# Routing products moved between the products of the first expert tile, rounded small sums, and the probability table written before the next weights are asked for

## The diff under test

Where routing products are issued, which are rounded, and when the probabilities are stored.

The products that sum the table of the first 12 groups (`slots_pre`) leave the last MLP step and are issued in three parts between the products of the first expert tile; both parts of the table now accumulate in one PSUM bank. The operands of the small sums (ranks, counts, carries) become float32r copies. Counts and the second tile's index are issued before the tile's last product. `keep_clock` adds two times three products whose result nobody reads, around the transposes of the first tile. VectorE makes the tile tables before it splits the second tile's rows, and copies the probabilities out before it waits for the second tile's product; TensorE transposes them halfway through that product. SyncE waits for the store of the probabilities before it asks for the next experts' weights. The second tile's output (in another bank) no longer waits for the first tile's scaling.

```diff
@@ -186,14 +186,18 @@
...
-        carry = place("x", "carry", [1, NG + 1])
+        carry = place("x", "carry", [1, NG + 2], R32)
...
-        onehot_pre = r3("onehot_pre", NE, NPRE)
-        incl_pre = r3("incl_pre", NE, NPRE)
-        onehot_fin = r3("onehot_fin", NE, NFIN)
-        incl_fin = r3("incl_fin", NE, NFIN)
+        onehot_pre = place("x", "onehot_pre", [G, NE, NPRE], R32)
+        incl_pre = place("x", "incl_pre", [G, NE, NPRE], R32)
+        onehot_fin = place("x", "onehot_fin", [G, NE, NFIN], R32)
+        incl_fin = place("x", "incl_fin", [G, NE, NFIN], R32)
         cnt_pre = place("x", "cnt_pre", [P, NE])
+        ones_r = place("x", "ones_r", [G, P], R32)
+        behind_r = place("x", "behind_r", [G, G], R32)
+        base_pre_r = place("x", "base_pre_r", [1, NE, NPRE], R32)
+        base_fin_r = place("x", "base_fin_r", [1, NE, NFIN], R32)
...
-        tab_pre = place("x", "tab_pre", [P, KEYS])
+        tab_1 = place("x", "tab_1", [P, 1])
...
@@ -479,6 +483,7 @@
 
             sp.wait_ge(exps_known, 1)
             sp.wait_ge(y_stored, 16 * NSTEP)
+            sp.wait_ge(p_stored, 16)
             used = nc.sync.value_load(used_tab[0:1, 0:1], min_val=1, max_val=NE)
             for j in range(1, NE):
                 with sp.If(used > j):
...
@@ -802,9 +807,9 @@
 
                 pe.wait_ge(pre_dve, 5)
                 dst = ps[0:G, 2, 0:NE * NPRE]
-                mm(dst, ones_g[:, :], flat(incl_pre), start=True, stop=False)
-                mm(dst, behind[:, :], flat(onehot_pre), start=False, stop=False)
-                mm(dst, ones_g[0:1, :], flat(base_pre), start=False, stop=True).then_inc(pre_pe, 1)
+                mm(dst, ones_r[:, :], flat(incl_pre), start=True, stop=False)
+                mm(dst, behind_r[:, :], flat(onehot_pre), start=False, stop=False)
+                mm(dst, ones_r[0:1, :], flat(base_pre_r), start=False, stop=True).then_inc(pre_pe, 1)
...
@@ -813,26 +818,23 @@
                     last = mm(ps[:, 1, 0:2], one_b_pre[:, g, :], val_0[:, g, :], start=(g == 0), stop=(g == NPRE - 1))
                 last.then_inc(pre_pe, 1)
 
-            def slots_pre():
-
-                pe.wait_ge(pre_dve, 8)
-                pe.wait_ge(rexp_done, DC * NSTEP)
-                for g in range(NPRE):
-                    last = mm(ps[:, 3, 0:KEYS], one_b_pre[:, g, :], val_pre[:, g, :], start=(g == 0), stop=(g == NPRE - 1))
-                last.then_inc(pre_pe, 1)
+            def slots_pre(gs):
+
+                for g in gs:
+                    mm(ps[:, 6, 0:KEYS], one_b_pre[:, g, :], val_pre[:, g, :], start=(g == 0), stop=False)
 
             def between(s, d, f):
...
@@ -880,7 +882,6 @@
                     if s == NSTEP - 1 and d == 1:
                         pe.wait_ge(slot_0, 1)
                     if s == NSTEP - 1 and d == 2:
-                        slots_pre()
                         tile_x(0, 0)
...
@@ -928,45 +929,52 @@
                 pe.wait_ge(ht_done, 2 * t + half + 1)
                 if half == 0:
                     pe.wait_ge(we_split, 8 * j + 8)
-                    wait(pe, o_scaled, t)
+                    if not isinstance(t, int) or t > 1:
+                        pe.wait_ge(o_scaled, t)
                 for f in range(half * FC // 2, (half + 1) * FC // 2):
                     last = product(ps[:, bank, :], hT_hi[:, f, :], hT_lo[:, f, :],
                                    we_hi[1][:, bass.ds(slot + f * DM, DM)], we_lo[1][:, bass.ds(third + f * DM, DM)], f, FC)
                 last.then_inc((o_half, o_done)[half], 1)
 
-            ranks, counts = ps[0:G, 6, 0:NE * NFIN], ps[:, 6, 64:64 + NE]
+            ranks, counts, slot_of_1 = ps[0:G, 3, 0:NE * NFIN], ps[:, 3, 64:64 + NE], ps[:, 4, 0:2]
 
             def rank_base():
 
-                pe.wait_ge(ytok_done, 3 * NSTEP)
-                mm(ranks, ones_g[:, :], incl_pre[:, :, NPRE - 1:NPRE].to_broadcast([G, NE, NFIN]), start=True, stop=False)
-                mm(ranks, ones_g[0:1, :], flat(base_fin), start=False, stop=False)
+                mm(ranks, ones_r[:, :], incl_pre[:, :, NPRE - 1:NPRE].to_broadcast([G, NE, NFIN]), start=True, stop=False)
+                mm(ranks, ones_r[0:1, :], flat(base_fin_r), start=False, stop=False)
 
             def rank_fin():
 
                 pe.wait_ge(rt_dve, 4)
-                mm(ranks, behind[:, :], flat(onehot_fin), start=False, stop=False)
-                mm(ranks, ones_g[:, :], flat(incl_fin), start=False, stop=True).then_inc(rt_pe, 1)
+                mm(ranks, behind_r[:, :], flat(onehot_fin), start=False, stop=False)
+                mm(ranks, ones_r[:, :], flat(incl_fin), start=False, stop=True).then_inc(rt_pe, 1)
 
             def count_fin():
 
                 pe.wait_ge(ranks_read, 1)
-                mm(counts, ones_g[:, :], incl_pre[:, :, NPRE - 1], start=True, stop=False)
-                mm(counts, ones_g[:, :], incl_fin[:, :, NFIN - 1], start=False, stop=True)
+                mm(counts, ones_r[:, :], incl_pre[:, :, NPRE - 1], start=True, stop=False)
+                mm(counts, ones_r[:, :], incl_fin[:, :, NFIN - 1], start=False, stop=True).then_inc(rt_pe, 1)
 
             def slot_1_fin():
 
                 pe.wait_ge(rt_dve, 5)
                 for g in range(NFIN):
-                    last = mm(ps[:, 6, P:P + 2], one_b_fin[:, g, :], val_1[:, g, :], start=(g == 0), stop=(g == NFIN - 1))
+                    last = mm(slot_of_1, one_b_fin[:, g, :], val_1[:, g, :], start=(g == 0), stop=(g == NFIN - 1))
                 last.then_inc(rt_pe, 1)
 
             def slots_fin():
 
                 pe.wait_ge(rt_dve, 6)
                 for g in range(NFIN):
-                    last = mm(ps[:, 6, 2 * P:2 * P + KEYS], one_b_fin[:, g, :], val_fin[:, g, :], start=(g == 0), stop=(g == NFIN - 1))
+                    last = mm(ps[:, 6, 0:KEYS], one_b_fin[:, g, :], val_fin[:, g, :], start=False, stop=(g == NFIN - 1))
                 last.then_inc(rt_pe, 1)
+
+            wide_ident = ident_r[:, :].unsqueeze(1).to_broadcast([P, 4, P])
+
+            def keep_clock(n):
+
+                for _ in range(n):
+                    mm(ps[:, 5, :].rearrange("p (a q) -> p a q", a=4), ident_r[:, :], wide_ident, start=True, stop=True)
 
             def send_p():
 
@@ -982,16 +990,25 @@
                     if (half, c) == (0, 2):
                         send_fresh(NG, rt_dve, rt_pe)
                     if (half, c) == (0, 3):
-                        send_local(NG, rt_dve, rt_pe)
+                        pe.wait_ge(ytok_done, 3 * NSTEP)
+                        send_local(NG, 5, rt_dve, rt_pe)
+                        rank_base()
+                        slots_pre(range(0, 2))
                         send_carry(NG, rt_dve, rt_pe)
-                        rank_base()
                     if (half, c) == (1, 0):
+                        slots_pre(range(2, 4))
                         rank_fin()
+                    if (half, c) == (1, 1):
+                        count_fin()
+                    if (half, c) == (1, 2):
+                        slots_pre(range(4, NPRE))
+                        slot_1_fin()
             last.then_inc(h_done, 1)
-            count_fin()
-            slot_1_fin()
+            keep_clock(3)
+            slots_fin()
+            pe.wait_ge(slot_1, 1)
             tile_ht(0)
-            slots_fin()
+            keep_clock(3)
             tile_out(0, of_first, 0, bank=7)
             tile_x(0, 1)
             tile_out(0, of_first, 1, bank=7)
@@ -1004,8 +1021,13 @@
             def tile(turn, n):
                 t = 2 * turn + n + 1
                 if is_first(turn, n):
-                    tile_h(1, of_first)
-                    send_p()
+                    pe.wait_ge(xgt_done, 2)
+                    for half in range(2):
+                        for c in range(DC):
+                            last = tile_h_part(of_first[1], of_first[2], half, c)
+                        if half == 0:
+                            send_p()
+                    last.then_inc(h_done, 1)
                     tile_x(1, 0)
                     tile_ht(1)
                     return
...
 
-            def one_value(dst, gs, a):
-
-                return vec.scalar_tensor_tensor(dst[:, :, 0], a_of[:, 0, gs], WHOLE + a * P, tokid[:, 0, gs], ALU.is_equal, ALU.mult)
+            def one_value(dst, col, gs, a):
+
+                return vec.scalar_tensor_tensor(dst[:, :, col], a_of[:, 0, gs], WHOLE + a * P, tokid[:, 0, gs], ALU.is_equal, ALU.mult)
 
             def one_b(dst, at, gs):
...
                     dve.wait_ge(logits_read, NPRE // GPS)
-                    vec.memset(carry[:, 0:1], 0.0)
-                    vec.memset(val_0[:, :, 1].bitcast(F32), 0.0)
+                    vec.memset(carry[:, 0:1].bitcast(F32), 0.0)
+                    vec.tensor_copy(ones_r[:, :], ones_g[:, :])
+                    vec.tensor_copy(behind_r[:, :], behind[:, :])
+                    vec.tensor_copy(base_pre_r[:, :, :], base_pre[:, :, :])
```

(84 more changed lines are left out.)

## The program it belongs to

```python
attn_out = _attn_ref(q, k, v)            # 4 x 8 heads, 576 tokens, block-causal, softmax
x = attn_out.transpose(0, 2, 1, 3).reshape(B, S, H * D)     # 2304 tokens x 512
# _moe_ref: token shift, squared relu, sigmoid gate
k = np.maximum(xk @ w_k, 0.0)            # 512 -> 1024
v = k * k @ w_v                          # 1024 -> 512
r = 1.0 / (1.0 + np.exp(-(xr @ w_r)))
x = r * v
# _moe2_ref: one expert of 8 for each token
logits = np.einsum('bsd,de->bse', x, w_gate)
local_gate = 1.0 / (1.0 + np.exp(-np.einsum('bsd,de->bse', x, w_local).squeeze(-1)))
for b in range(B):
    prev_e = -1
    for s in range(S):
        fresh_e = int(np.argmax(logits[b, s]))
        if s == 0 or local_gate[b, s] < 0.5:
            e = fresh_e
        else:
            e = prev_e if prev_e >= 0 else fresh_e
        prev_e = e
        ls = logits[b, s] - logits[b, s].max()
        p = np.exp(ls)
        p /= p.sum() + 1e-09
        h = np.maximum(x[b, s] @ w1[e], 0.0)        # 512 -> 1024
        out[b, s] = p[e] * (h @ w2[e])              # 1024 -> 512
```

## Where the time went without the edit

| quantity | value |
|---|---|
| median of 3 runs | 790.4 us (788.62 to 791.24) |
| profiled execution, its own time | 792.63 us |
| its span in the trace | 790.8 us |
| PE busy | 757.6 us (96%) |
| DVE busy | 476.6 us (60%) |
| ACT busy | 350.2 us (44%) |
| mean granted TensorE clock | 0.986 of full speed |
| chain that ended last | PE 86%, DVE 7%, ACT 2%, issue 2%, DMA 1% |

### Profiler output for the unedited kernel

The page is one execution under the profiler, slowest core; times in us unless marked ns, Lnnn a source line. Parts: engine busy times, 40 slices in busy tenths (PEclk is TensorE's granted clock), DMA queues, the critical chain, the costliest instruction groups (busy, mean ns, idle before and its releaser), DMA issues.

```text
span 790.8 us, 13317 instructions
## 1 busy us (share of the span) xinstructions
PE 757.6 (96%) x4031; PEld 660.5 (84%) x4032; DVE 476.6 (60%) x844; ACT 350.2 (44%) x673; POOL 182.4 (23%) x211
## 2 busy tenths in 40 slices
PE   5999999999999999999999999979999999999993
PEld 4778788787889999999999998768888788888882
DVE  7677778777586766859486796522212844453261
ACT  4667677676661616244250441212122734443350
POOL 3244544544200000000020000123132332323221
PEclk9999999999999999999999999899999999999997
DMA  5566666552000010000101161283110166341000
GB/s 166 184 198 178 227 190 185 174 148 71 29 4 1 1 41 1 28 14 1 40 1 41 28 240 41 102 306 126 41 44 27 40 233 247 122 157 39 28 13 8
DMA packets 43061, 74.39 MB, mean 94 GB/s; under 512 B 10061, under 2 KB 20470, under 8 KB 43012
## 3 DMA queue, kind: packets, MB, share of 16 engines
q1 hardware_dynamic: 38676, 64.30, 24.3%
q0 software_dynamic: 4336, 9.47, 3.3%
HBM read 65.31 MB, written 10.57 MB: 96 GB/s over the span
## 4 chain that ended last, share of the span: by engine, by line
PE 86%; DVE 7%; ACT 2%; issue 2%; DMA 1%; ACTq 0%; DVEq 0%; POOL 0%; POOLq 0%
PE ps L772 19%; PE ps L773 18%; PE ps L774 18%; PE ps L725 12%; PE ps L703 4%; PE ps L704 3%; PE ps L678 3%; DVE sig L1413 3%; PE ps L922 2%; PE ps L762 2%; PE ps L681 2%; PE ps L842 1%; DMA p_scratch<-p_rows 1%; ACT we_hi L1179 1%; DVE xm_k_lo L1345 0%
## 5 line engine op out<-in xcount | busy, mean ns | idle before, releaser
L725 PE MATMUL ps<-pT,v_sb 128*128 128x320 f32 (+4 forms) x448 | 113.3, 376 | 0.0
L725 PEld LDWEIGHTS ps<-pT,v_sb 128*128 128x128 f32 (+1 forms) x448 | 76.8, 194 | 19.4 <-issue 8.6
L772 PE MATMUL ps<-we_hi,hT_hi 128*128 (+1 forms) x176 | 74.3, 422 | 4.2 <-DVE o_sb L1700 4.2
L772 PE MATMUL ps<-we_hi,xgT_hi 128*128 (+1 forms) x176 | 70.6, 401 | 1.5 <-issue 1.5
L773 PE MATMUL ps<-we_lo,hT_hi 128*128 (+1 forms) x176 | 70.5, 400 | 0.0
L773 PE MATMUL ps<-we_lo,xgT_hi 128*128 (+1 forms) x176 | 70.3, 400 | 0.0
L774 PE MATMUL ps<-we_hi,xgT_lo 128*128 (+1 forms) x176 | 70.3, 399 | 0.0
L774 PE MATMUL ps<-we_hi,hT_lo 128*128 (+1 forms) x176 | 70.2, 399 | 0.0
L1200 ACT ACTIVATE hT_hi<-ps 128x512 fp32r<-128x512 f32 x44 | 26.1, 598 | 99.1 <-PE ps L922 55.2
L512 POOL TENSOR_TENSOR hi<-qk_raw,hi 64x576 fp32r<-64x576 f32 x32 | 44.8, 1400 | 97.7 <-DVE aug L1278 97.5
L772 PE MATMUL ps<-ksq_hi,wv_hi 128*128 128x384 f32 x192 | 65.9, 343 | 0.9 <-DVE yT L1427 0.9
(11 more groups left out here) (249 smaller groups left out, 1679.8 us busy)
## 6 DMA issues: line engine op xcount, KB each, us to landing
we_raw<-w SPq DMA_DIRECT2D x12, 2048.0 KB, 11.3
qk_raw<-qkT SPq DMA_DIRECT2D x32, 576.0 KB, 3.8
v_sb<-v SPq DMA_DIRECT2D x16, 320.0 KB, 4.9
inv<-inv_scratch SPq DMA_DIRECT2D x32, 144.0 KB, 4.3
y_scratch<-ytok SPq DMA_DIRECT2D x6, 768.0 KB, 3.4
wk_raw<-w_k SPq DMA_DIRECT2D x8, 256.0 KB, 4.8
wv_raw<-w_v SPq DMA_DIRECT2D x8, 256.0 KB, 5.1
wr_raw<-w_r SPq DMA_DIRECT2D x4, 256.0 KB, 4.5
```

The costliest lines, as they stand in the source:

```text
L725: last = mm(ps[:, OUTB + half, q0 - 256 * half:q1 - 256 * half], v_sb[0:rows, j % 2, c, cols], pT[0:rows, i % 2, at + q0:at + q1], start=( ...
L772: mm(dst, a_hi, b_hi, start=(k == 0), stop=False)
```

## A guess before measuring

TensorE sets the expert stage's end except where routing and probabilities come late. Gains of 4.4 us (probabilities) and 1.8 to 2.5 us (routing) sum to 6.2 to 6.9 us: 784.0 us, allowing for clock falls elsewhere, range 781.0 to 787.3 us.

## Timing with the edit

New time over old: 0.9922, so faster.

The changed kernel takes 784.49 us (median of 6 runs, 783.86 to 785.28) against 790.61 us (median of 6, 788.62 to 793.01): a ratio of 0.9922 with a 95% interval of 0.9904 to 0.9940, or 6.1 us less. Forecast were 784.0 us and a range of 781.0 to 787.3 us. The profiled executions span 790.8 and 782.1 us. That difference of 8.7 us is wider than the one between the medians; the profiled execution of the kernel before took 792.63 us, 2 us over its median.

What follows compares the result with a forecast made beforehand.

Steps and rivals of the forecast that it cites:

- The store takes about 2 us instead of 5.5, and is issued some 2 us earlier: Expert stage, 9 KB probabilities store: about 2 us instead of 5.47, issued some 2 us earlier, with the weights held back.
- With the store early and the wait dropped, 2.95 us of idle time and 1.5 us of clock go: TensorE at the second tile's output: the whole 2.95 us idle go, and about 1.5 us of clock if it stays fed.
- a forecast of 4.4: Store and probabilities in the expert stage: idle time and lost clock there sum to 4.4 us gained.
- The weights come some 5 us later and are first split about 80 us after, so they cost nothing: Next experts' weight loads: some 5 us later, but first split about 80 us after that, so no cost.
- The twelve products leave the MLP step and return partly in idle time, 2 us of the clock come back, 0.5 us from the rounded sums, 0.7 us lost: Routing: twelve products (1.30 us) move, 2 us clock and 0.5 us sums gained, 0.7 us lost; about 1.8 to 2.5 us gained.
- The 3.1 us of lost clock that the prediction read: Routing, windows 491 to 495 and 499 to 503 us: clocks of 0.71, 0.50, 0.50 and 0.73, 3.1 us lost.
- The strongest way to a slower end: Routing and gathers: clock falls anyway, products and fillers in series, late weights and table eat 4.4 us; about 793 us; slower 0.04.

## Review

### Why the prediction was right, and where its terms were not

The main cause of the 6.1 us (790.61 to 784.49 us, ratio 0.9922) is the store part: the probabilities are made and stored earlier, the next experts' weights are asked for only after that store, and the second tile's output doesn't wait for the first tile's scaling. TensorE lost 2.95 us of idle time and some clock there, and loses neither now. With these edits alone in the kernel before, the time fell by 4.2 us to a ratio of 0.9947 (0.9927 to 0.9967). With everything but these edits the ratio was 0.9979 (0.9964 to 0.9995). The forecast of 784.0 us lay 0.5 us from the median, with 6.2 to 6.9 us of gain in its sum.

**"The store takes about 2 us instead of 5.5, and is issued some 2 us earlier": right.** It took 1.6 us with the weights held back and 5.1 us when the changed kernel let the weights go first. By the Trainium skill's "DMA: Bandwidth & Descriptors", section "Queues, rings and completion order", each DMA engine takes packets in turn from the queue rows that have work. The traces fit that: the same 9 KB took 1.6 us by itself and 5.1 to 5.5 us beside 2 MB loads. The store was issued at 508.70 instead of 514.50 us, and 4.1 us of that are the earlier start of the third tile's work (512.33 instead of 516.40 us), so 1.7 us earlier beside it.

**"With the store early and the wait dropped, 2.95 us of idle time and 1.5 us of clock go": right in size, and wrong on how the way to the scaling gets shorter.** The stretch from the transposes of the second tile's rows to those of the fifth tile's fell from 35.60 to 31.21 us, by 4.39 us, for a forecast of 4.4. But the contention didn't end with the store. The weights, let go when it has landed, meet the gather of the probabilities, and VectorE got these only at 519.90 us, 7.7 us after GpSimd began to issue the gather at 512.19 us; in the kernel before they were there 2.8 us after (521.84 to 524.60 us). The scaling ended at 520.65 us, after TensorE had begun the second output at 518.48 us. From the store's issue to the scaling it took 11.2 us, against 10.1 us before, though the store was 3.9 us faster. In the kernel before this gather had met a pause of the loads (a DMA share of 0.54 and 0.34 from 521 to 525 us); in the changed one the share was 0.87 to 1.03 from 513 to 519 us. With the weights not held back the way took 10.2 us, and 9.3 to 9.5 us in three other traces in which they were, so the faster store shortens it by 0.8 us at best. Beside TensorE's work, counted from the third tile's first product, the scaling began 7.6 us in, against 8.2 us before: the earlier issue gave 1.7 us and the longer way took back 1.1 us.

Besides the earlier issue two things kept TensorE fed. One is the dropped wait. Put back, the wait cost 0.5 us of idle time and 0.8 us of the stretch in its trace, in an execution where the gather landed 1.7 us sooner. Nor is the dropped wait the cause alone: made in the kernel before by itself it gave 790.18 us, ratio 0.9983 (0.9964 to 1.0002), and the idle time came back as 3.15 us ahead of the fifth tile's rows, whose gather took 7.4 us. The other thing is this gather of the fifth tile's rows. Issued at 525.86 us, before the second pair of weight loads is asked for at 527.14 us, it took 3.4 us in the changed kernel and landed before TensorE wanted it at 530.62 us; it took 7.1 to 7.4 us in three traces in which the weights weren't held back. With only the hold taken out of the changed kernel TensorE waited 1.04 us for it, and the stretch was 1.3 us longer; the ratio of 0.9942 (0.9920 to 0.9963) isn't clear of the changed kernel's 0.9922. The prediction didn't name this gather, and that it falls between two weight loads was no part of its reasoning: there the size was met with some luck.

**"The weights come some 5 us later and are first split about 80 us after, so they cost nothing": right.** The delay was mis-sized: SyncE asks for them at 511.82 us instead of 508.67 us, 3.2 us later, which is 7.2 us later beside the third tile's start. ScalarE first splits the second expert's weights at 602.32 us, some 90 us later, against 611.05 us before: the same 8.7 us earlier as the end of the kernel.

**"The twelve products leave the MLP step and return partly in idle time, 2 us of the clock come back, 0.5 us from the rounded sums, 0.7 us lost": the single terms don't hold as sized, and their sum of 1.8 to 2.5 us was met only against some executions.** The MLP stretch ahead of the first tile lost 1.31 us, the twelve products' 1.30 us. The stretch ahead of it, which holds the small sums of the first 12 groups that became one pass, is 0.49 us shorter, as forecast; over eight traces it is 183.73 to 183.78 us with the old code and 183.24 to 183.30 us with the new. The routing stretch fell from 18.62 to 17.00 us in the two traces compared, so the three terms come to 3.4 us there. But the old routing code had 17.05 us in two other traces, and against these the three come to 1.85 us. In those two traces the clock falls once (0.59 and 0.56 in adjacent windows of 2 us, 1.7 us lost, in the one where only the store part was changed); in the changed kernel it stays at 1.00. So the clock did come back, and what the routing took over, 1.3 us of table products with it, used it up. The 3.1 us of lost clock that the prediction read hold a second fall, from 499 to 503 us, that neither of the two other traces has. Its execution, at 792.63 us and a mean clock of 0.986, was 2 us over the median. It wasn't alone: of 19 executions of that kernel measured beside the experiments seven had a mean clock of 0.987 or less, and six of these took over 792.8 us. With everything but the store part the medians fell by only 1.2 us, as the store stretch grew by 1.3 us.

This also gives an account of the whole. Without attention (0.92 us of drift) the traces differ by 0.49 + 1.31 + 1.62 + 4.39 = 7.8 us. With the routing stretch at 17.05 us, as in the other traces of the old routing code, it is 6.2 us, and the medians differ by 6.1 us. The fit is argued and not shown: no trace tells at which places the clock falls in a median execution.

**"The strongest way to a slower end": didn't come.** It wanted the clock to fall all the same and the late table to hold the gathers back. In the changed kernel's trace the clock didn't fall in that stretch, and neither did it in the trace without the six fillers (routing stretch 17.00 us, clock 1.00). But without them five of seven executions had a mean clock of 0.988 and took 786.69 to 787.83 us, while the two at 0.993, the traced one among them, took 784.31 and 785.47 us; the changed kernel's six were all at 0.992 or 0.993. So the fillers may well guard the clock in most executions. The median without them was 787.02 us, ratio 0.9941 (0.9915 to 0.9966), and this interval holds the changed kernel's 0.9922: their worth stays open.

### What to carry to other kernels

Holding a large prefetch back shortens the small transfer ahead of it (9 KB took 5.5 us beside the weights and 1.6 us ahead of them), but count the whole chain: the next gather met the same weights, and the way from the store to the scaling took 11.2 us instead of 10.1 us (9.3 to 9.5 us in three other traces). What paid was to issue the chain earlier, not to wait where no wait is needed, and a later gather that fell into the pause between two loads (3.4 us instead of 7.1 us). Where one wait is taken off the main engine, look for the next transfer in the same chain, because the lateness is paid there (2.95 us became 3.15 us). Before you count lost clock as a gain, see whether a second trace of the same code loses it at the same place. And before you call an edit worthless from one trace, look whether that execution is like the others: the kernel without fillers was traced in one of its two fast ones of seven.

### What the runs showed of the hardware that I had not expected

The granted clock falls at different places in executions of the same code. In the stretch of the first expert tile the old routing code had two falls (0.71 and 0.50 at 491 to 495 us, 0.50 and 0.73 at 499 to 503 us) in one trace, and a single one in two others. An idle time of about 3 us doesn't settle it either. After 2.95 us the clock fell in the kernel before (to 0.50), and after 3.0 us in the changed kernel with its store part undone (0.50 from 521 to 527 us); after 3.15 us in the kernel before without its wait for the scaling it stayed at 1.00. It also stayed at 1.00 after the 0.5 us of the changed kernel with its wait put back.

A gather that GpSimd issues is quick or slow by whether it meets a pause between the weight loads. The gather of the fifth tile's rows took 3.4 us in the changed kernel, issued in a window with a DMA share of 0.21, and 7.1 us in the same kernel with the weights not held back, issued in one with 0.94.
